# The exact squares of a feed-forward layer made on ScalarE instead of VectorE, in a fused attention and feed-forward kernel

### What does this kernel compute?

```python
def _attn_ref(r, k, v, w, a, b):
    ...
    for t in range(S):
        y[:, :, t] = np.einsum('bhd,bhde->bhe', rt, state)
        Sa = np.einsum('bhde,bhe->bhd', state, at)
        state_decay = state * wt[:, :, None, :] - np.einsum('bhd,bhe->bhde', Sa, bt)
        state = state_decay + np.einsum('bhd,bhe->bhde', vt, kt)

def _moe_ref(x, w_in, w_out):
    h = x @ w_in
    r = np.maximum(h, 0.0)
    g = r * r
    return g @ w_out

def _moe2_ref(x, domain_probs, w1, w2):
    p = domain_probs / (domain_probs.sum(-1, keepdims=True) + 1e-09)
    for e in range(E):
        h = np.maximum(x @ w1[e], 0.0)
        out += p[:, e:e + 1] * (h @ w2[e])
```

### What does the change do?

ScalarE makes `GF` as the square of `RL`, ahead of `GH`, and VectorE only subtracts. The bank of `up` comes free with `RL`, no longer with `GF`. Before ScalarE writes `RL` and `GF` again it now waits for `GH` and `GL` of two blocks earlier.

```diff
--- before.py
+++ after.py
@@ -758,7 +758,7 @@
                         pe.wait_ge(xb_lo, blk + 1)
                 up_bank(i, U1B[g % 2], UB_F, f, XB_hi[blk % 2], XB_lo[blk % 2], XB_tail[blk % 2],
                         slice(0, BT)).then_inc(up_b, 1)
-                banks_u.free[i] = gf_b, at + 1
+                banks_u.free[i] = rl_b, at + 1
 
             def down(at):
 
@@ -938,12 +938,7 @@
                                   ALU.subtract).then_inc(xb_lo, 1)
 
             def square(at):
-                i = banks_u.take()
-                dve.wait_ge(rl_b, at + 1)
-                if at == 0:
-                    dve.wait_ge(inv_saved, 64)
-                dve.scalar_tensor_tensor(out=GF[at % 2][:, :], in0=bank[i][:, :], scalar=0.0, in1=RL[at % 2][:, :],
-                                         op0=ALU.max, op1=ALU.mult).then_inc(gf_b, 1)
+                banks_u.take()
                 dve.wait_ge(gf_b, at + 1)
                 dve.wait_ge(gh_b, at + 1)
                 dve.tensor_tensor(GL[at % 3][:, :], GF[at % 2][:, :], GH[at % 3][:, :].bitcast(F32),
@@ -1174,11 +1169,13 @@
                 if at == 0:
                     act.wait_ge(inv_saved, 64)
                 if at >= 2:
-                    act.wait_ge(gf_b, at - 1)
+                    act.wait_ge(gh_b, at - 1)
+                    act.wait_ge(gl_b, at - 1)
                 act.activation(RL[at % 2][:, :], bank[i][:, :], ACT.Relu).then_inc(rl_b, 1)
+                act.wait_ge(rl_b, at + 1)
+                act.activation(GF[at % 2][:, :], RL[at % 2][:, :], ACT.Square).then_inc(gf_b, 1)
                 if at >= 3:
                     act.wait_ge(down_b, at - 2)
-                act.wait_ge(rl_b, at + 1)
                 act.activation(GH[at % 3][:, :], RL[at % 2][:, :], ACT.Square).then_inc(gh_b, 1)
                 if f == 1 and g + 2 < NG:
                     load_up(act, g + 2)
```

### Where does the old version spend its time?

One profiled execution on the slowest core, in us unless ns is written; L12 is line 12 of the kernel. 1 busy time (PEld: TensorE's weight loads), 2 busy tenths in 40 slices (PEclk: granted clock), 3 DMA queues, 4 the chain that ended last, 5 costly groups with the idle time before them and its releaser, 6 DMA issues.

```text
span 1531.1 us, 37390 instructions
## 1 busy us (share of the span) xinstructions
PE 1388.8 (91%) x16320; PEld 1195.3 (78%) x16320; DVE 782.5 (51%) x1137; ACT 486.1 (32%) x861; POOL 397.7 (26%) x731
## 2 busy tenths in 40 slices
PE   3187879899898989999979999999999999999999
PEld 2176757777777877778767899899899998899898
DVE  7836637767767677554565543333333333333333
ACT  1032334444544544455554312121121212121111
POOL 0525447548448356440010101010010101010000
PEclk9996689999999989999999999999999999999999
DMA  5545554764754846542533301001010101000011
GB/s 145 120 107 123 140 135 103 177 159 113 194 139 119 198 115 149 140 123 68 159 116 120 126 6 38 1 1 38 1 39 0 39 1 38 1 1 1 1 48 56
DMA packets 143718, 130.06 MB, mean 85 GB/s; under 512 B 98628, under 2 KB 113988, under 8 KB 142532
## 3 DMA queue, kind: packets, MB, share of 16 engines
q1 hardware_dynamic: 111364, 92.93, 23.2%
q10 hardware_dynamic: 32192, 34.74, 8.6%
HBM read 107.19 MB, written 20.45 MB: 83 GB/s over the span
## 4 chain that ended last, share of the span: by engine, by line
PE 72%; DVE 11%; issue 5%; DMA 4%; POOL 4%; ACT 3%; SPq 2%; ACTq 0%; DVEq 0%; POOLq 0%
PE bank L739 31%; PE bank L747 21%; PE bank L779 6%; DVE CI L845 2%; POOL LU L1287 2%; PE bank L783 2%; POOL PROD L1285 2%; PE bank L573 1%; PE bank L711 1%; PE bank L560 1%; DMA LN<-blocks_scratch 1%; PE bank L716 1%; DVE KBT L856 1%; PE bank L676 1%; ACT GH L1182 1%
## 5 line engine op out<-in xcount | busy, mean ns | idle before, releaser
L747 PE MATMUL bank<-UC,HH 128*128 128x320 f32 x1536 | 345.6, 309 | 1.4 <-DVE X L1029 1.4
L1241 ACT ACTIVATE HH<-bank 128x512 fp32r<-128x512 f32 x192 | 114.1, 598 | 523.6 <-PE bank L739 523.6
L739 PE MATMUL bank<-XC_hi,UC 128*128 128x512 f32 x768 | 270.4, 392 | 1.2 <-DVE HL L1054 1.2
L1054 DVE SCALAR_TENSOR_TENSOR HL<-bank,HH 128x512 fp32r<-128x512 f32 x192 | 132.0, 691 | 254.6 <-ACT HH L1241 254.4
L747 PEld LDWEIGHTS bank<-UC,HH 128*128 128x128 f32 x1536 | 258.6, 188 | 3.8 <-DVE X L1029 1.8
L747 PE MATMUL bank<-UC,HL 128*128 128x320 f32 x768 | 237.0, 309 | 0.0
L1303 POOL TENSOR_TENSOR UC<-RAWC,UC 128x2816 fp32r<-128x2816 f32 x8 | 50.1, 6258 | 657.8 <-ACT UC L1209 657.8
L1033 DVE SCALAR_TENSOR_TENSOR X<-bank,P,X 128x320 f32<-128x320 f32 x168 | 92.5, 551 | 171.5 <-PE bank L747 171.5
L739 PEld LDWEIGHTS bank<-XC_hi,UC 128*128 128x128 f32 x768 | 144.1, 188 | 32.5 <-DVE HL L1054 1.5
L739 PE MATMUL bank<-XB_hi,U1B 128*128 128x512 f32 x384 | 148.8, 428 | 22.7 <-DVE XB_lo L937 15.3
L1287 POOL TENSOR_TENSOR LU<-LU,PROD 128x30 f32<-128x30 f32 (+4 forms) x330 | 161.1, 488 | 25.8
(11 more groups left out here) (112 smaller groups left out, 2571.4 us busy)
## 6 DMA issues: line engine op xcount, KB each, us to landing
U1R<-in_wb ACTq DMA_DIRECT2D x46, 384.0 KB, 3.3
U2R<-in_wb ACTq DMA_DIRECT2D x46, 320.0 KB, 3.8
RAWC<-in_wc SPq DMA_DIRECT2D x8, 1408.0 KB, 6.2
KBT<-in_kb SPq DMA_DIRECT2D x24, 416.0 KB
RV<-in_rv SPq DMA_DIRECT2D x12, 832.0 KB
VU<-in_vn SPq DMA_DIRECT2D x12, 640.0 KB
LN<-blocks_scratch SPq DMA_DIRECT2D x24, 256.0 KB, 4.0
CT<-in_w SPq DMA_DIRECT2D x24, 211.2 KB
```

The costliest lines, as they stand in the source:

```text
L739: t = pe.matmul(bank[i][:, :], lhs, rhs, start=n == 0, stop=n == len(pairs) - 1)
L747: t = pe.matmul(bank[i][:, 0:DM], g[:, f, cols], wt, start=f == 0 and n == 0, stop=f == n_f - 1 and n == 2)
L1054: dve.scalar_tensor_tensor(out=HL[step % 2][:, f, :], in0=bank[i][:, :], scalar=0.0, in1=HH[step % 2][:, f, :].bitcast(F32), op0=ALU.max, ...
L1241: act.activation(HH[step % 2][:, f, :], bank[i][:, :], ACT.Relu).then_inc(hh_c, 1)
```

### How long did it take before?

| | before |
|---|---|
| median of 3 executions | 1530.26 us (1528.13 to 1536.26) |
| profiled execution, its own time | 1532.89 us |
| span of the profiled execution | 1531.1 us |
| TensorE matmul, busy | 1388.8 us (91%) |
| VectorE busy | 782.5 us (51%) |
| ScalarE busy | 486.1 us (32%) |
| GpSimd busy | 397.7 us (26%) |
| granted TensorE clock, mean | 0.967 of full speed |

### What was predicted before the run?

TensorE, 93.8 and 95.3 us busy of two 100 us stretches, was taken to set the pace. About 20 us won on VectorE less 8 to 12 us given back, about half let through, made 4 us saved: 1526 us, range 1516 to 1536.

### What happened to the run time?

The kernel now needs 0.62% more time.

| | before | after |
|---|---|---|
| median | 1533.26 us (1528.13 to 1537.17, 6 runs) | 1542.75 us (1540.4 to 1545.9, 6 runs) |
| ratio to the kernel before, 95% interval | | 1.0062 (1.0033 to 1.009) |
| span of the profiled execution | 1531.1 us | 1540.9 us |
| VectorE, ScalarE, GpSimd busy | 782.5, 486.1, 397.7 us | 718.3, 535.9, 411.6 us |

The account below looks back on a forecast made before the run.

Parts of the forecast that it names:

- TensorE sets the pace, and little can be won: From 200 to 860 us TensorE is busy most of the time; other engines can win at most some 5%, about 35 us.
- Three or four places in each attention step where VectorE is late, each 0.69 us cheaper without its square, worth 20 us: In some eight attention steps, VectorE's max-and-multiply lies on the chain that ended last; removing it gives about 20 us.
- The remainder `GL` comes 0.6 us later, VectorE's next work shifts with it, and that gives back 8 to 12 us: Where VectorE waits for ScalarE, the added square delays the remainder and ScalarE's next eviction, once or twice a step: 8 to 12 us.
- Half of the net gain gets through to TensorE, as it waited only 14.7 us for the masks: Of the net 8 to 12 us in the attention stage, TensorE's own load lets about half through: 4 us saved.
- The matmuls that use the remainder don't wait, as they come two pieces later: In the feed-forward blocks the remainder is wanted only two pieces later, so its matmuls lose no time.
- The strongest other side, 1540 us, as ScalarE's longer block holds up its copies of the attention results: Copies late at nearly every attention step, 0.63 us paid some 20 times: 1540 us; chance 0.13 for slower by over 0.5%.

### Why was the prediction wrong?

The prediction was 1526 us, 4 us faster, with a range of 1516 to 1536 us; the kernel is 9.5 us slower, 1542.75 against 1533.26 us.

**The main cause** is the order of VectorE's queue: VectorE now stands and waits for ScalarE's second square, and everything issued behind that wait is late. A block's remainder `GL` ended 2.12 us after the start of `RL` before the change and 2.58 us after it (medians of 96 blocks), as the two squares now follow one another on ScalarE where one used to run beside VectorE's. VectorE waits for the second square in program order, so the attention masks, the weight remainders and the token remainders behind `GL` are late too, and for these TensorE does wait: for the masks 25.2 us instead of 14.7, for one weight remainder 12.8 us instead of 8.9. An added square ahead of the signal that VectorE waits for cost 27.5 us, with VectorE's own square kept; the same added square behind that signal cost 4 us. In the changed kernel, issuing only the subtraction a block later brought the loss from 0.62% (0.33 to 0.90%) down to 0.26% (0.08 to 0.44%). In the traces of the kernel before and the changed one 6.8 us of the 9.8 us between the spans show as longer busy time of TensorE, at a granted clock of 0.963 against 0.967, so the lower clock is part of how the loss shows; no run tells its share.

**TensorE sets the pace, and little can be won:** right. It stayed 91% busy, and leaving VectorE's square out without any replacement gave 0.16% (0 to 0.31%).

**Three or four places in each attention step where VectorE is late, each 0.69 us cheaper without its square, worth 20 us:** this is the step that failed. Measured alone, the relief gave 0 to 5 us. The prediction counted the square's presence on the chain that ended last as time to be won. But the idle time before VectorE's block was already 131.2 us, for ScalarE's `RL`, and another condition was to follow, the wait for ScalarE's `GH`: without its square VectorE reached that wait 0.69 us sooner and stood there. Of 62.7 us of work taken off, the time that VectorE is held by a block fell by 6 us (267.6 to 261.7 us) with the relief alone, and in the changed kernel it rose to 283.0 us.

**The remainder `GL` comes 0.6 us later, VectorE's next work shifts with it, and that gives back 8 to 12 us:** the mechanism was right. The delay was 0.46 us, since the two squares start 0.54 us apart, less than the 0.63 us that each is shown to take. The size was off: the prediction counted only the once or twice in a step where the rounded square itself is named on the chain, which over eight steps at 0.6 us comes to 5 to 10 us. With next to nothing gained on the other side, the give-back is the whole loss of 9.5 us or more; and the added square ahead of the signal cost some 23 us more than the one behind it, at a delay of about 0.66 us. Every instruction behind `GL` inherits the delay, also where the chain names another line. How the 9.5 us divides inside the attention stage between masks, weight remainders, GpSimd's chain and the lower clock isn't settled by these runs. GpSimd was 13.9 us longer busy in the changed kernel, its share of the chain that ended last went from 4% to 11%, and one wait of TensorE for the attention masks, 3.65 us up to 635.28 us, goes back along that chain over ScalarE's `RL` and a DMA to GpSimd's arithmetic. In the last 17 blocks, where GpSimd has no attention work, the change alone still cost 0.35% (0.16 to 0.54%).

**Half of the net gain gets through to TensorE, as it waited only 14.7 us for the masks:** this carried no weight in the miss, as halving doesn't turn a gain into a loss. But 11.4 of the 14.7 us were one single wait, at 213 us, and the wait grew to 25.2 us, so what TensorE had waited before set no bound for what the change could cost.

**The matmuls that use the remainder don't wait, as they come two pieces later:** right, and misleading. With the subtraction issued a whole block later they still showed no wait for `GL` in the list of TensorE's waits. It is the neighbours in the queue that count, not the consumer.

**The strongest other side, 1540 us, as ScalarE's longer block holds up its copies of the attention results:** nearly the measured time, but by a cause that is the smaller part, so the number was near by luck. ScalarE's own copies held up behind the longer block are worth about 4 us (the added square behind the signal: 1.003, interval 1.0013 to 1.0047).

How the runs line up, with the time that VectorE is held by the blocks from 200 to 860 us, its busy time and the idle time before it added:

| kernel | VectorE held, us | ratio to before |
|---|---|---|
| before | 128.3 + 139.3 = 267.6 | 1 |
| relief of VectorE alone | 66.6 + 195.1 = 261.7 | 0.9984 |
| square added behind the signal | 128.0 + 128.4 = 256.4 | 1.0030 |
| the change, subtraction a block later | 66.1 + 5.1 = 71.2 | 1.0026 |
| the change in the last 17 blocks only | 116.3 + 152.6 = 268.9 | 1.0035 |
| the change in the first 79 blocks only | 78.1 + 202.3 = 280.4 | 1.0059 |
| the change | 65.3 + 217.7 = 283.0 | 1.0062 |
| square added ahead of the signal | 129.0 + 172.1 = 301.1 | 1.0173 |

The three kernels in which VectorE is held for less time than before all lie within 0.3% of it, and above it the ratio rises with the time held, up to the slowest, though the intervals of neighbours overlap. Below it the sum says nothing: where VectorE is held for only 71.2 us nothing further is won, as TensorE then waits 16.8 us for the inverse blocks of GpSimd, and with 256.4 us the kernel is slower than with 261.7. The idle time in this sum also holds VectorE's waits for TensorE's matmuls, so it doesn't price the kernels.

### What carries over to other kernels?

An instruction that joins the results of two engines is worth what the later one decides: before taking work off its engine, see which wait comes next in that engine's own order, and by how much the moved work delays it. If it is delayed, what pays is everything behind it in the queue, not its consumer; so either hand over the signal before the added work, or issue the joining instruction later, behind work that doesn't depend on it. Neither was free here: each left about 4 us of loss. Added work on an engine at 35% can cost more time than taking work off one at 50% saves, and a place on the chain that ended last isn't time to be won until the next condition there is known.

### What did the runs show of the hardware?

GpSimd's multiplies and adds were slowed by some VectorE instructions and not by others. For 432 of them from 200 to 640 us of the kernel before, each was paired with the VectorE instruction that it overlaps most, and its time over the shortest one of the same shape was averaged. Five of the groups, 297 of the 432:

```
VectorE instruction overlapped           n    mean excess, ns
none                                    90     5
GF = max(bank, 0) * RL  (PSUM, SBUF)    57     4
GL = GF - GH            (SBUF, SBUF)    48   246
U2B = U2R - U2B, 512 wide (SBUF, SBUF)  22   430
reciprocal CI <- CT     (SBUF)          80   152
```

So the square that the change takes off VectorE was one that cost GpSimd nothing, while the subtraction stays, and the total excess rose from 70.8 to 83.6 us as the remaining instructions met GpSimd elsewhere: under the reciprocals it went from 12.1 to 21.0 us.

The mean of 152 ns for a reciprocal hides two cases, and what stands behind the reciprocal on VectorE tells them apart. One place of the changed kernel:

```profile
243.01 1.74 DVE L845 RECIPROCAL CI<-CT 104x256 f32<-104x256 f32 x1
243.43 2.14 POOL L1284 TENSOR_TENSOR LU<-LU,PROD 128x119 f32<-128x119 f32 x1
244.68 0.62 DVE L944 TENSOR_TENSOR GL<-GF,GH 128x512 fp32r<-128x512 f32 x1
```

The GpSimd instruction starts under the reciprocal and ends behind the subtraction that follows without a gap; the shortest of its shape takes 0.41 us. In the eight traces of this case there are 224 such reciprocals from 200 to 640 us. Behind 71 of them a subtraction with both inputs in SBUF (`GL` or `U1B`) starts at once, and in 64 of the 71 a GpSimd instruction that began under the reciprocal took 0.7 to 2.3 us longer than the shortest of its shape. Behind the other 153 comes a gap or the square with one input in PSUM, and there none took over 0.04 us longer. In the kernel before, `GF` stood between such a reciprocal and `GL`; in the changed kernel `GL` followed at once four times, three of them with a long GpSimd instruction; with the subtraction issued a block later it did so 14 times, all 14 with an excess of 1.7 to 2.1 us. That goes with GpSimd's busy time of 397.7, 411.6 and 418.2 us in the three kernels. Why seven of the 71 were short stays open.

The Trainium skill, GPSIMD Engine Reference, section Specifications, says that GpSimd's SBUF interfaces are shared with VectorE, with contention from instructions that have two SBUF inputs or run in a two-port mode. The trace agrees for the subtractions (246 and 430 ns) and for the square with one input in PSUM (4 ns); whether the reciprocals run in a two-port mode no run shows.
